# Sums and low parts of layer 2's inputs moved from GpSimd to VectorE, with buffers rearranged

### What does this kernel compute?

```python
# r, k, v: (4, 8, 768, 48); w, u: (8, 48)
for t in range(S):
    cur = einsum('bhd,bhe->bhde', u * k[t], v[t])
    y[t] = einsum('bhd,bhde->bhe', r[t], state + cur)
    state = w * state + einsum('bhd,bhe->bhde', k[t], v[t])
x = y as (3072 tokens, 384)
x = ((x @ w_a) * (x @ w_b)) @ w_out          # layer 1: 384 -> 1536 -> 384
h = x @ w_in                                 # layer 2: 384 -> 2048
g = h * clip(h + 3, 0, 6) / 6
out = g @ w_out2                             # 2048 -> 384
```

### What was edited?

VectorE makes the low parts of the 15 input forms and the low parts of g of the first tile, which GpSimd made; GpSimd has no work left in layer 2. The sums and low parts of the next pair are a list of 27 pieces of work (`X_WORK`), placed by `X_PLACES` two by two between VectorE's 16 low parts of the second tile's g; those of the first pair lie one to a slot in layer 1's last tile. The order and the operands of the sums change: forms 3, 2 and 1 are made from earlier forms. The raw inputs get a buffer of their own (`x_raws`) and are loaded ahead of the pair's first chunk of weights; the sums are written to buffers for results of the units, to the spare buffer, or over raw blocks. The ring of input weights moves to memory that is free before layer 1 ends, and is loaded ahead of the output weights; six blocks of these take its old place. GpSimd's 32 preparations alternate between input and output weights.

```diff
-X_STEPS = (8, 4, 5, 10, 9, 11, 12, 1, 3, 2, 15, 14, 6, 13, 7)
-X_AT = {form: n for n, form in enumerate(X_STEPS)}
+X_AT = AT_ORDER
+X_SUMS = (12, 9, 1, 14, 3, 2, 10, 7, 6, 11, 15, 13)
+X_WORK = (("sum", 12), ("sum", 9), ("sum", 1), ("sum", 14), ("sum", 3), ("low", 1), ("sum", 2), ("low", 3), ("low", 9),
+          ("sum", 10), ("low", 2), ("low", 14), ("sum", 7), ("low", 5), ("low", 4), ("sum", 6), ("low", 10),
+          ("sum", 11), ("low", 7), ("low", 6), ("sum", 15), ("low", 12), ("low", 11), ("sum", 13), ("low", 8),
+          ("low", 15), ("low", 13))
+X_PLACES = ((0, 1), (1, 2), (2, 4), (4, 5), (5, 7), (7, 9), (9, 11), (11, 13), (13, 15), (15, 17), (17, 19), (19, 21),
+            (21, 23), (23, 25), (25, 27), (27, 27))
+X_IN = dict(a=7, b=10, c=2, d=14, e=12, f=3)
 HELD = 3
-X_SLOTS = (2, 4, 6, 13, 15, 17, 19, 21, 23, 25, 26, 28, 29, 31, 32)
+X_FIRST_SLOT = 6
...
             x_first = sb("x_forms_first", [P, FORMS - HELD, 2, TOK], F32R, layer2, ALIGN)
-            ring = sb("w_in2_ring", [P, RINGS, CHUNK, 2, P], F32R, layer2, ALIGN)
+            down_h = sb("w_out2_h", [P, 6, 2, DM], F32R, layer2, ALIGN)
             g_cut3 = sb("g_cut3", [P, 1, 2, TOK], F32R, layer2, ALIGN)
...
-            out2_raw = sb("w_out2_raw", [P, 2, DM], of=layer2)
-            out2_cut = sb("w_out2_cut", [P, 2, 2, DM], F32R, layer2)
...
-        down_g = sb("w_out2_g", [P, 12, 2, DM], F32R, align=ALIGN)
+        ring = sb("w_in2_ring", [P, RINGS, CHUNK, 2, P], F32R, align=ALIGN)
+        down_g = sb("w_out2_g", [P, 5, 2, DM], F32R)
         spare = sb("spare", [P, 2, TOK])
+        down_e = sb("w_out2_e", [P, 1, 2, DM], F32R)
+        with ExitStack() as staging:
+            out2_raw = sb("w_out2_raw", [P, 2, DM], of=staging)
+            out2_cut = sb("w_out2_cut", [P, 2, 2, DM], F32R, staging)
+        x_raws = sb("x2_raws", [P, 2 * KC, TOK])
...
         def x_raw(t, c):
-            return tmp2[:, KC * t + c]
+            return x_raws[:, KC * t + c]
 
         def x_buffer(form):
 
-            return {8: x_raw(0, 2), 4: x_raw(1, 0), 5: x_raw(1, 1), 10: spare[:, 0], 9: spare[:, 1], 11: spare[:, 0],
-                    12: x_raw(0, 1), 1: x_raw(0, 0), 3: spare[:, 1], 2: spare[:, 0], 15: spare[:, 1],
-                    14: spare[:, 0], 6: x_raw(1, 0), 13: x_raw(1, 2), 7: x_raw(0, 2)}[form]
-
-        X_FREED_BY = {11: 10, 3: 9, 2: 11, 15: 3, 14: 2, 6: 4, 7: 8}
+            return {12: held("e"), 9: spare[:, 0], 1: spare[:, 1], 14: held("d"), 3: held("f"), 2: held("c"),
+                    10: held("b"), 7: held("a"), 6: x_raw(1, 0), 11: x_raw(0, 0), 15: x_raw(0, 1), 13: x_raw(1, 2),
+                    8: x_raw(0, 2), 4: x_raw(1, 0), 5: x_raw(1, 1)}[form]
+
+        def x_low_done(p, form):
+            return FORMS * p + X_AT[form] + 1
...
         def keep_prepared(sp, e):
 
-            sp.wait_ge(s_ready, e + 1)
-            if e < PER_PAIR:
-                n = CHUNK if e < PER_PAIR - 1 else 4
-                sp.dma_start(in2_kept[e].rearrange("p (f z j) -> p f z j", f=CHUNK, z=2)[:, 0:n],
-                             in2_cut[:, 0:n].bitcast(F32)).then_inc(s_kept, 16)
-                if e == PER_PAIR - 1:
-                    sp.wait_ge(s_kept, 16 * PER_PAIR)
-                    load_out2_raw(sp, 0)
-                    load_out2_raw(sp, 1)
-                elif e % 3 == 2:
-                    load_raw(sp, (e + 1) // 3)
-            else:
-                e -= PER_PAIR
-                sp.dma_start(out2_kept[e].rearrange("p (z j) -> p z j", z=2), out2_cut[:, e % 2].bitcast(F32)).then_inc(s_okept[e % 2], 16)
-                if e + 2 < PER_PAIR:
-                    load_out2_raw(sp, e + 2)
+            if e % 2 == 0:
+                keep_in2(sp, e // 2)
+            else:
+                keep_out2(sp, e // 2)
 
         def load_x_raw(sp, p):
             for t in range(2):
...
-                sp.dma_start(tmp2[:, KC * t:KC * (t + 1), :], x2T_v[:, :, tile * TOK:(tile + 1) * TOK]).then_inc(s_xraw, 16)
+                sp.dma_start(x_raws[:, KC * t:KC * (t + 1), :], x2T_v[:, :, tile * TOK:(tile + 1) * TOK]).then_inc(s_xraw, 16)
...
             load_x_raw(sp, 0)
+            sp.wait_ge(s_kept, 16 * PER_PAIR)
             sp.wait_ge(s_y, CHUNKS)
             sp.wait_ge(s_x_cut, B * TILES)
-            for q in range(12):
+            for n in range(RINGS):
+                load_chunk(sp, n)
+            for q in range(6):
                 load_out2(sp, q, s_dg)
             sp.wait_ge(s_ub, N1 * TILES)
-            for n in range(RINGS):
-                load_chunk(sp, n)
+            for q in range(6, 12):
+                load_out2(sp, q, s_dh)
             load_out2(sp, 12, s_dc)
...
             for n in range(RINGS + 1, PER_PAIR * PAIRS):
-                if n > PER_PAIR and n % PER_PAIR == RINGS - 1:
+                if n % PER_PAIR == 0:
                     p = n // PER_PAIR
-                    sp.wait_ge(s_low_early, PER_PAIR * p)
-                    sp.wait_ge(s_low_late, PER_PAIR * (p - 1) + 1)
-                    sp.wait_ge(s_mult2, 2 * PER_PAIR * p)
-                    sp.wait_ge(s_st, 16 * (2 * p + 2))
+                    sp.wait_ge(s_xlow, FORMS * p)
+                    sp.wait_ge(s_st, 16 * TILES)
                     load_x_raw(sp, p)
                 load_chunk(sp, n)
...
         def prepare(pool, e):
-            if e < PER_PAIR:
-                prepare_in2(pool, e)
-            else:
-                prepare_out2(pool, e - PER_PAIR)
-
-        def x_low2(pool, p, n):
-            form = X_STEPS[n]
-            pool.wait_ge(s_xhigh, FORMS * p + n + 1)
-            nc.gpsimd.tensor_tensor(out=x_form(form)[:, LO], in0=x_buffer(form), in1=x_form(form)[:, HI].bitcast(F32),
-                                    op=ALU.subtract).then_inc(s_xlow, 1)
-
-        def low_early(pool, p, i):
-
-            k = 2 * PER_PAIR * p + i
-            o = EARLY_OUTS[i % 3] if i < 3 * UNITS else "a"
-            pool.wait_ge(s_high2, k + 1)
-            nc.gpsimd.tensor_tensor(out=g_slot(k)[:, LO], in0=held(o),
-                                    in1=g_slot(k)[:, HI].bitcast(F32), op=ALU.subtract).then_inc(s_low_early, 1)
-
-        def pool_layer2(pool):
-            for p in range(PAIRS):
-                if p == 0:
-                    for n in range(FORMS):
-                        x_low2(pool, 0, n)
-                for i in range(PER_PAIR):
-                    low_early(pool, p, i)
-                if p + 1 < PAIRS:
-                    for n in range(FORMS):
-                        x_low2(pool, p + 1, n)
+            if e % 2 == 0:
+                prepare_in2(pool, e // 2)
+            else:
+                prepare_out2(pool, e // 2)
...
-        def x_high2(act, p, n):
-            form = X_STEPS[n]
-            if n < HELD:
-                act.wait_ge(s_xraw, 16 * 2 * (p + 1))
-            else:
-                act.wait_ge(s_xsum, (FORMS - HELD) * p + n - HELD + 1)
+        def x_high2(act, p, form):
+            n = X_AT[form]
+            if form in X_SUMS:
+                act.wait_ge(s_xsum, x_sum_done(p, form))
             if p > 0:
...
-            if t == TILES - 1 and slot in X_SLOTS:
-                x_high2(act, 0, X_SLOTS.index(slot))
+            if t == TILES - 1 and 0 <= slot + 1 - X_FIRST_SLOT < len(X_WORK):
+                what, form = X_WORK[slot + 1 - X_FIRST_SLOT]
+                if what == "low":
+                    x_high2(act, 0, form)
...
-                act.wait_ge(s_xlow, FORMS * (p + 1))
+                act.wait_ge(s_xlow, x_low_done(p, X_IN[o]))
...
-                for i in range(PER_PAIR - 1, PER_PAIR + 5):
-                    high2(act, p, i)
-                evacuate2(act, 2 * p)
-                n = 0
-                for i in range(PER_PAIR + 5, 2 * PER_PAIR):
-                    high2(act, p, i)
-                    if p + 1 < PAIRS:
-                        for n in range(n, min(n + 3, FORMS)):
-                            x_high2(act, p + 1, n)
-                        n = min(n + 1, FORMS)
+                high2(act, p, PER_PAIR - 1)
+                for n in range(PER_PAIR):
+                    high2(act, p, PER_PAIR + n)
+                    if n == 4:
+                        evacuate2(act, 2 * p)
+                    if p + 1 < PAIRS and n + 1 < PER_PAIR:
+                        for what, form in X_WORK[slice(*X_PLACES[n])]:
+                            if what == "low":
+                                x_high2(act, p + 1, form)
...
-        def x_sum(dve, p, n):
-
-            form = X_STEPS[n]
-            if n == HELD:
+        def x_sum(dve, p, form):
+
+            if form == X_SUMS[0]:
                 dve.wait_ge(s_xraw, 16 * 2 * (p + 1))
-                if p > 0:
-                    dve.wait_ge(s_sum, summed(p - 1, UNITS - 1, "d"))
-            if form in X_FREED_BY:
-                dve.wait_ge(s_xlow, FORMS * p + X_AT[X_FREED_BY[form]] + 1)
-            if form in (1, 3, 2, 6, 13, 7):
```

(136 more changed lines are left out.)

9 lines of the change are left out of this document (4 added, 5 removed).

### Where does the old version spend its time?

The page is one execution under the profiler, slowest core; times in us unless marked ns, Lnnn a source line. Parts: engine busy times, 40 slices in busy tenths (PEclk is TensorE's granted clock), DMA queues, the critical chain, the costliest instruction groups (busy, mean ns, idle before and its releaser), DMA issues.

```text
span 931.5 us, 15774 instructions
## 1 busy us (share of the span) xinstructions
PE 897.2 (96%) x6265; PEld 727.8 (78%) x6265; DVE 450.5 (48%) x712; ACT 394.8 (42%) x786; POOL 383.7 (41%) x453
## 2 busy tenths in 40 slices
PE   8999999989998999999999999997899996999998
PEld 6788888868886878888888778886688884788887
DVE  7746344425442545333233356456564647456631
ACT  6644333233233333333233356563465563365642
POOL 4976406876987453225012312227222137031300
PEclk9999999999998999999999999999999998899999
DMA  8652324344344434235710263332043340143100
GB/s 313 196 175 96 114 60 147 125 170 135 113 138 152 145 105 147 98 106 188 257 48 1 89 239 114 110 113 99 29 147 116 133 158 1 57 147 130 35 35 35
DMA packets 42960, 112.19 MB, mean 120 GB/s; under 512 B 3968, under 2 KB 15872, under 8 KB 42880
## 3 DMA queue, kind: packets, MB, share of 16 engines
q1 hardware_dynamic: 38480, 102.49, 32.7%
q10 hardware_dynamic: 4400, 8.65, 2.4%
HBM read 85.04 MB, written 26.08 MB: 119 GB/s over the span
## 4 chain that ended last, share of the span: by engine, by line
PE 72%; POOL 13%; DVE 5%; issue 4%; DMA 4%; ACT 1%; SPq 0%; POOLq 0%; ACTq 0%; DVEq 0%
PE up_ps L957 23%; PE acc_ps L1111 16%; PE acc_ps L971 11%; PE att_ps L1027 11%; PE up_ps L1027 6%; POOL w_in_cut L744 4%; POOL w_in_cut L747 3%; DMA w_in_cut_kept<-w_in_cut 2%; POOL w_in_sum L733 2%; DVE spare L1594 1%; DMA tmp<-layer_out_T 1%; PE att_ps L849 1%; DVE g_cut L1655 1%; DVE tmp L1594 1%; POOL x_forms_held L802 1%
## 5 line engine op out<-in xcount | busy, mean ns | idle before, releaser
L957 PE MATMUL up_ps<-x_cut,w_up 128*128 128x512 f32 x1296 | 309.4, 393 | 0.2 <-ACT x_cut L1200 0.2
L957 PEld LDWEIGHTS up_ps<-x_cut,w_up 128*128 128x128 f32 x1296 | 243.4, 189 | 53.9 <-issue 3.0
L1111 PE MATMUL acc_ps<-g_cut,w_out_g 128*128 128x512 f32 x648 | 168.2, 403 | 19.2 <-DVE g_cut L1655 18.0
L971 PE MATMUL acc_ps<-g_cut,w_down 128*128 128x512 f32 x648 | 160.7, 395 | 6.7 <-DVE g_cut L1700 6.7
L1111 PEld LDWEIGHTS acc_ps<-g_cut,w_out_g 128*128 128x128 f32 x648 | 124.9, 194 | 50.4 <-DVE g_cut L1655 22.4
L810 POOL TENSOR_TENSOR g_cut<-tmp,g_cut 128x512 fp32r<-128x512 f32 x48 | 61.5, 1294 | 227.0 <-ACT g_cut L1401 227.0
L971 PEld LDWEIGHTS acc_ps<-g_cut,w_down 128*128 128x128 f32 x648 | 122.6, 190 | 33.9 <-DVE g_cut L1700 7.9
L1695 DVE TENSOR_TENSOR tmp<-tmp,up_ps 128x512 f32<-128x512 f32 x72 | 49.5, 688 | 156.2 <-PE up_ps L957 155.7
L1258 ACT ACTIVATE g_cut<-tmp 128x512 fp32r<-128x512 f32 x72 | 45.5, 632 | 136.1 <-DVE tmp L1695 135.8
L1027 PE MATMUL att_ps<-x_forms_first,w_in_ring 128*128 128x512 f32 x375 | 99.7, 390 | 2.1 <-DMA w_in_ring<-w_in_cut_kept 1.9
L1252 ACT ACTIVATE tmp<-up_ps 128x512 f32<-128x512 f32 x72 | 43.0, 598 | 100.2 <-PE up_ps L957 100.2
(11 more groups left out here) (158 smaller groups left out, 1161.7 us busy)
## 6 DMA issues: line engine op xcount, KB each, us to landing
w_in_ring<-w_in_cut_kept SPq DMA_DIRECT2D x45, 640.0 KB, 3.9
nat<-in_natural SPq DMA_DIRECT2D x20, 704.0 KB, 6.6
rkT<-in_rk_turned SPq DMA_DIRECT2D x20, 512.0 KB, 4.1
w_in_cut_kept<-w_in_cut SPq DMA_DIRECT2D x15, 640.0 KB, 3.6
w_out_cut_kept<-w_out_cut SPq DMA_DIRECT2D x16, 384.0 KB, 7.4
layer_out_T<-stage ACTq DMA_DIRECT2D x6, 768.0 KB, 3.9
tmp<-layer_out_T SPq DMA_DIRECT2D x6, 768.0 KB, 5.2
w_out_g<-w_out_cut_kept SPq DMA_DIRECT2D x12, 384.0 KB, 7.3
```

Of the source, the lines that this page charges most:

```text
L957: mm = pe.matmul(up_ps[:, m, :], w_up[i // PB][:, a, m, c, cols], x_cut[:, t % 2, b, c, :], start=(z == 0), stop=(z == len(order) - 1))
L971: mm = pe.matmul(acc_ps[:, j, :], w_down[:, a, i, j * P:(j + 1) * P], g_cut[:, (t * N1 + i) % GR, b, :], start=(i == 0 and z == 0), stop=( ...
L1111: mm = pe.matmul(acc_ps[:, j, :], out2_at(q)[:, a, j * P:(j + 1) * P], g_slot(k)[:, b, :], start=(n == 0 and z == 0), stop=(n == PER_PAIR ...
```

### What were the times without the change?

| | us |
|---|---|
| median of 3 runs | 928.73 (925.0 to 930.26) |
| profiled execution, its own time | 933.3 |
| its span in the trace | 931.5 |
| TensorE busy | 897.2 (96%), granted clock 0.985 |
| VectorE busy | 450.5 (48%) |
| ScalarE busy | 394.8 (42%) |
| GpSimd busy | 383.7 (41%) |

### What did the forecast say?

TensorE was taken to bound the kernel, short of input where the change acts. From 928.7 us, -26.4 + 2 between pairs, -1.9 for the ring's first weights and -3.4 in layer 1 sum to -29.7: 899 us, range 891 to 908.

### What happened to the run time?

Change in run time: -4.0%.

The changed kernel takes 892.3 us (median of four runs, 892.06 to 892.56) against 929.5 us before (median of four, 925.0 to 934.06). The ratio is 0.9599, 95% interval 0.9552 to 0.9647: 37.2 us less, where 29.7 less were forecast. The range of 891 to 908 us holds the time, close to its lower end.

A forecast was written before the change was run, and what follows sets the result against it.

The forecast's parts named there:

- The stretches: Between pairs of tiles: 26.4 us of missing matmuls come back, 18.0 of waits and some 8 of slower clock, less 2 us.
- what sticks: Between pairs: 2 us left as allowance, as VectorE's 43 operations, 29.2 us, fit only narrowly in TensorE's 32 us.
- What made the stretches long: Between pairs: long low parts, up to 1790 ns, read as SBUF contention with GpSimd; sums waiting for one another without own buffers.
- Weights of the ring: First weights of the ring, now loaded ahead: 1.9 us off the path.
- Layer 1: Layer 1's waits for VectorE, 6.7 us: about half, 3.4 us, goes as GpSimd's preparation is spread.
- The units: Inside the units: VectorE gets three more low parts, 2.0 us in about 16 us, which fits.
- The rival: In the 15 units: VectorE's longer queue misses by over 2 us each, +31 us, ending at 930 us; slower given 0.03.
- The four terms: Whole kernel: -26.4 and +2 between pairs, -1.9 for the ring's first weights, -3.4 in layer 1; sum -29.7 us.

### Why was the prediction right about the gain and 7.5 us short of its size?

The main cause of the gain: the two stretches between pairs of tiles, where TensorE stood for VectorE's low parts of g. VectorE came late because GpSimd made the low parts of the next pair's inputs beside it and because the sums waited for their inputs and for buffers. From the first output step of a stretch to the first product of the next pair they took 44.6 and 47.6 us before and take 32.6 and 32.6 us now, TensorE busy throughout at the full clock: 27.0 us. The rest is layer 1: undoing the spread of GpSimd's preparation alone cost 10.1 us (902.4 against 892.3 us). The whole gain is 37.2 us, where 29.7 were forecast.

**The stretches, right and a little low.** The prediction counted the missing matmuls, 26.4 us of them, left 2 us for what sticks and so put 24.4 us; the traces give 27.0, and nothing stuck. Counting matmuls against an undisturbed slice was right, since it takes in both the waits (18.0 us) and what the lowered clock cost (9.0 us, forecast as some 8). VectorE's 43 operations fitted between: they were reckoned at 0.68 us each, 29.2 us, and start every 0.60 us in the trace, 26 us, so the margin against TensorE's 32.6 us was wider than thought.

**What made the stretches long, right but simplified.** The prediction named two things: GpSimd slowing VectorE in SBUF, and sums that wait for one another's buffers. The runs show that it took both. With only the low parts of the forms of pairs 1 and 2 moved from GpSimd to VectorE in the kernel before, the time fell from 930.4 to 911.0 us and the stretches to 36.7 and 36.4 us, so the old buffers and order alone cost 7.8 of the 27.0 us. With only those low parts put back on GpSimd in the changed kernel, VectorE's operations again took up to 1.78 us, but the time was 893.8 us and the stretches 33.5 us each, so GpSimd's work alone costs 1.8 us. The other 17.4 us come only with both: before, slow operations met sums that started late (VectorE stood 8.1 us for the raw inputs' DMA) and that had to wait for GpSimd to free one of two spare buffers (9.7 us of VectorE in 4 waits). How much of this is the slowing of VectorE and how much the waiting for GpSimd's buffers isn't shown, since every run that took GpSimd's work out took out both. The Trainium skill, page "SBUF — State Buffer", section "Who interferes with whom", says that a VectorE instruction with two SBUF inputs contends with a GpSimd instruction that reads SBUF. The traces agree: 1.78 us instead of 0.69 beside GpSimd's real low parts. Of VectorE's two-port modes, which by the same section of the Trainium skill a `tensor_tensor` like these has not, it says that whoever issues first has the shared pair of ports for the whole instruction. Here turns of one instruction each fit the 1.78 us, but not unrelated GpSimd subtractions, 15 to a stretch: they left VectorE at 0.69 us, and the first of them took 21.2 us.

**Weights of the ring, right.** The prediction gave the wait for the first weights of layer 2, now loaded earlier, 1.9 us; the traces give 2.1: the first product came 4.14 us after the last step of layer 1 began, and comes 2.05 us after it now.

**Layer 1, mis-sized, and this is the step that failed.** The prediction took half of the 6.7 us that TensorE waited there, 3.4 us, as what spreading GpSimd's preparation of weights gives. With the old order of preparation put back the kernel lost 10.1 us, of which 6.2 us are those waits again, in two places. The other 4 us are what came with them: TensorE's granted clock stood at 0.83 in the 10 us of the first and 0.92 in the 30 us of the second, and at 1.00 in both in the changed kernel. The two windows held 44 matmuls fewer, 10.0 us at 0.227 us each. Two errors add up. All of the waiting went, not half, because it had one source: GpSimd, late from a run of heavy preparations, delivered its product for the attention chunk late; VectorE stood up to 6.6 us at the reduction that needs it, and the product and low part of g queued behind. This chain was in the trace before, in VectorE's waits ("own" for GpSimd's "nat", 18.3 us in 4 times), which the prediction hadn't read. And it priced the lost clock in the stretches between pairs, but not in layer 1.

**The units, right.** The rival was that three more low parts per unit would make VectorE late for TensorE, 31 us over 15 units. TensorE has no new wait inside them, and the products of pairs 0 and 1 take 88.8 and 87.8 us, as before.

The four terms sum to 24.4 + 1.9 + 3.4 = 29.7 us forecast; with layer 1 at its measured 10.1 us and the others as forecast it is 36.4, against 37.2 measured. That the two are so close is partly chance: with the stretches and the ring as the traces have them, 27.0 and 2.1, it is 39.2, where the traced execution before was 3.8 us slower than the median.

### What carries over to other kernels?

Where the engine that bounds a kernel stands still for two or more reasons in the same stretch, the gain of removing one isn't its share of the whole: here either of two removals alone brought back 19 or 25 of 27 us. For each short wait of the bounding engine read on, to what its releaser had stood for: two waits of 3 to 4 us in layer 1 had one remedy upstream, on an engine that the bounding one hardly ever waits for. Price a wait with the clock that goes with it, by counting its matmuls against those of an undisturbed slice.

### What did the runs show of the hardware that was not expected?

GpSimd and VectorE can exclude each other in either direction. With VectorE issuing 33 operations in 20 us without a pause, each on two SBUF inputs, one GpSimd subtraction of 128x500 took 21.2 us in place of 1.27, and VectorE stayed at 0.69 us. With GpSimd's real low parts, and a pause of 0.59 us of VectorE ahead of the first slow operation, they took turns, 1.7 us each on GpSimd and 1.78 us on VectorE. That the pause decides is the likeliest reading and isn't shown. The form of GpSimd's result (fp32 or fp32r), and whether its next operation could start at once, made no difference to the 21 us.
